# Two chained MLPs behind an attention: six of eight column pairs of x2 @ w2_in as seven block products over both halves of a tile, with streamed weights

### What does this kernel compute?

```
s = softmax(normalize(k).T @ normalize(q) / tau)     # per batch, C x C
x = (v @ s)                                          # B*N = 12032 rows, C = 256
x = (sigmoid(x @ w_gate) * (x @ w_val)) @ w_out      # d_ff 1536
h = x @ w2_in                                        # 256 -> 2048
return (h - tanh(h)) @ w2_out                        # 2048 -> 256
```

### What does the change do?

- The two subs of a tile are now worked together. Of the eight pairs of column blocks of x2 @ w2_in, two are plain products (24 matmuls a pair, as before) and six are seven block products over both subs (21 matmuls). These need four sums of x2 for a tile, split into parts, and for each pair the ScalarE copies and VectorE additions that the first MLP's block products have.
- w2_in is no longer held: both its plain and its summed records are read through the ring, which has five buffers.
- g of the second sub is kept in on-chip memory (`g_kept`), and its eight output steps run one after the other at the end.
- For the first sub the first two of the T sums (`first_t_of`) and the lo parts of g move from VectorE to GpSimd. The two output sums of a tile (`sum_out`) move into the first MLP of the next tile, and the sums of v (`sum_vt`) go to GpSimd.

The order of the instructions on each engine, cut to the core:

```diff
 TensorE
-            def both_subs(t, w, nxt, first=False):
-                for k in range(BOTH):
-                    for e in range(2):
-                        P_(t, k, e, w, first)
-                    if k >= 2:
-                        O(t, k - 2, w, first)
+            def both_subs(t, w, nxt):
+                P_plain(t, 0, w)
...
+                P_plain(t, 1, w)
+                for m in range(PLAIN, PAIRS):
+                    opening_of_p(t, m, w)
+                    opening_of_o(t, m - 2, w)
+                    end_of_p(t, m, w)
+                    end_of_o(t, m - 2, w)
+                if nxt:
+                    opening_of_seam(t, nxt)
+                    opening_of_o(t, PAIRS - 2, w)
+                    end_of_o(t, PAIRS - 2, w)
+                    end_of_gate(t + 1, 0, nxt)
+                    for k in range(PAIRS - 1, BOTH - 1):
+                        opening_of_o(t, k, w)
+                        end_of_o(t, k, w)
+                    opening_of_o(t, BOTH - 1, w)
+                    return
+            def opening_of_p(t, m, w):
+                n, flat = sub_p(t, m), loaded("P", t, m)
+                pe.wait_ge(g_made, g_place(t, m - 1, A_))
+                u_product(p_steps, flat, X2, "M1", w)
...
+                pe.wait_ge(g_made, g_place(t, m - 1, D_))
+                u_product(p_steps, flat, X2, "M5", w)
...
+                pe.wait_ge(g_made, g_place(t, m - 1, B_))
+                u_product(p_steps, flat, X2, "M6", w)
+                pe.wait_ge(g_made, g_place(t, m - 1, C_))
+                u_product(p_steps, flat, X2, "M7", w)
+                pe.wait_ge(p_copied, 2 * n + 1)
+                u_product(p_steps, flat, X2, "M2", w)
+            def end_of_p(t, m, w):
+                n, flat = sub_p(t, m), slot_of("P", t, m)
+                pe.wait_ge(p_summed, 4 * n + 2)
+                u_product(p_steps, flat, X2, "M3", w)
...
+                pe.wait_ge(p_summed, 4 * n + 4)
+                u_product(p_steps, flat, X2, "M4", w)
 GpSimd
             def both_subs(t, w, nxt):
-                for k in range(BOTH):
+                lo_of_x2_t(t, 0, w)
+                lo_of_x2_t(t, 1, w)
+                lo_of_x2_t(t, 2, w)
+                lo_of_x2_t(t, 3, w)
+                if nxt:
+                    lo_of_vt(t, 0)
+                for m in range(1, PAIRS):
+                    first_t_of(t, m - 1, w)
+                    lo_of_g(t, m - 1, w)
+                    lo_of_t(t, m - 1, w)
+                    if nxt and m in VT_AT:
+                        lo_of_vt(t, VT_AT.index(m))
+                first_t_of(t, PAIRS - 1, w)
+                lo_of_g(t, PAIRS - 1, w)
+                lo_of_t(t, PAIRS - 1, w)
+                for k in range(PAIRS, BOTH):
                     lo_of_t(t, k, w)
 VectorE
+                for m in range(PLAIN, PAIRS):
...
+                    add_to_d(p_steps, p_copied, p_summed, n, w, other_summed, other_done, True)
+                    second_t_of(t, m - 1, w)
+                    add_to_c(p_steps, p_summed, n, w, True)
+                    for i in TANH_ORDER:
+                        g_of(t, m, i, w)
...
+                for k in range(PAIRS, BOTH):
+                    first_t_of(t, k, w)
+                    second_t_of(t, k, w)
+                    lo_of_g(t, k, w)
+            def second_t_of(t, k, w):
...
+                if k < PAIRS:
+                    dve.wait_ge(t_first_pool, PAIRS * t + k + 1)
...
+                dve.tensor_tensor(t2, flat[:, W:W + half], t1, ALU.subtract
+                                  ).then_inc(t_second_made, 1)
...
+                dve.tensor_tensor(t4, t2, flat[:, W + half:W + w], ALU.subtract
                                   ).then_inc(t_sums_made, 1)
 ScalarE
+                for m in range(PLAIN, PAIRS):
+                    hold_p(t, m, w)
+                    hi_of_g(t, m - 1, w, fold)
+                    tanh_of(t, m, A_, w, nxt)
+                    hi_of_t(t, m - 1, w)
...
+                    tanh_of(t, m, D_, w, nxt)
+                    tanh_of(t, m, B_, w, nxt)
+                    tanh_of(t, m, C_, w, nxt)
+                hi_of_g(t, PAIRS - 1, w)
+                if nxt:
+                    hold_seam_gate(t, nxt)
+                hi_of_t(t, PAIRS - 1, w)
+                for k in (PAIRS, PAIRS + 1):
+                    hi_of_g(t, k, w)
+                    hi_of_t(t, k, w)
+                for n in range(4):
+                    copy_m(t, 0, w, n)
+                for k in range(PAIRS + 2, BOTH):
+                    hi_of_g(t, k, w)
+                    hi_of_t(t, k, w)
+                    if nxt and k == PAIRS + 3:
+                        sigmas(pair_no(t + 1, 0), 0, nxt, t)
```

More of the change, by code:

```diff
@@ L165, in attn_two_mlp_kernel @@
             u_stage = sb("u_stage", [P, WCOLS], F32, stages)
-        with ExitStack() as between_o:
-            m_copy_b = sb("m_copy_b", [P, 4 * W], F32, between_o)
-            held = sb("held", [P, 3, W], F32, between_o)
         g2_middle = sb("g2_1", [P, 2 * PRODUCTS * (W // 2)], F32R)
+        with ExitStack() as between_x:
+            m_copy_a = sb("m_copy_a", [P, 4 * W], F32, between_x)
+            raw_hi = sb("raw_hi", [P, KC, W], F32R, between_x)
+            sb("x2_gap", [P, W], F32, between_x)
+            m_copy_b = sb("m_copy_b", [P, 4 * W], F32, between_x)
+            raw_lo = sb("raw_lo", [P, KC, W], F32R, between_x)
+        x2_hi, x2_lo = pair("x2", [P, PRODUCTS, W])
+        with ExitStack() as early_g:
+            qk_in = sb("qk_in", [P, BUFS, 2, CB, C], F32, early_g)
+            sq_sum = sb("sq_sum", [P, 2, CB, C], F32, early_g)
+        with ExitStack() as between_g:
+            g1_hi, g1_lo = pair("g1", [P, 4, W], between_g)
+            v_t = sb("v_t", [P, 8, W], F32, between_g)
+        with ExitStack() as start_of_p:
+            sb("g_gap", [P, 6 * W], F32, start_of_p)
+            v12_hi, v12_lo = pair("v12", [P, W], start_of_p)
+        g_kept = sb("g_kept", [P, PAIRS, 2 * W])
+        with ExitStack() as early_f:
+            logits = sb("logits", [P, KC, C], F32, early_f)
+            expd = sb("expd", [P, KC, C], F32, early_f)
+            ssq = sb("ssq", [P, C + KC], F32, early_f)
+            root = sb("root", [P, C + KC], F32, early_f)
+            norm = sb("norm", [P, C + KC], F32, early_f)
+            neg_max = sb("neg_max", [P, KC], F32, early_f)
+            exp_sum = sb("exp_sum", [P, KC], F32, early_f)
+        func_out = sb("func_out", [P, 4, W])
+        t_even = sb("t_even", [P, 4, W // 2])
+        v_in = sb("v_in", [P, KC, TB, Q])
+        t_odd = v_in[:, :, :, :].rearrange("p h j c -> p (h j c)").rearrange(
+            "p (n c) -> p n c", n=4)
+        out_sb = sb("out_sb", [P, KC, TB, Q])
+        held = sb("held", [P, 3, W])
+        att = sb("att", [P, KC, C])
+        att_t_hi, att_t_lo = pair("att_t", [P, KC, C])
+        ident = sb("ident", [P, P])
+        ones = sb("ones", [P, P])
         ssq_kept = sb("ssq_kept", [P, C + KC])
+        late_max = sb("late_max", [P, KC])
+        late_sum = sb("late_sum", [P, KC])
         tau_inv = sb("tau_inv", [P, 2])
@@ L351, in attn_two_mlp_kernel @@
             cut = slice(f, f + WCOLS // KC)
-            pieces.append((rows[:, :, cut], win_hi[:, :, cut], win_lo[:, :, cut]))
+            pieces.append((rows[:, :, cut], None, None))
         rows = w2_out.rearrange("(a p) c -> p a c", p=P)
@@ L532, in load_o, with load_p @@
+            def load_p(t, m, first=False):
+                if m < PLAIN:
+                    if first and m == 0:
+                        sp.wait_ge(plain_stored, 16)
+                    load_ring("P", t, m, w2_plain[m], 4 * C)
+                    return
+                if first and m % 2 == 0:
+                    sp.wait_ge(comb_stored[m // 2 - 1], 16)
+                load_ring("P", t, m, w2_sums[m - PLAIN])
             def load_o(t, k, first=False):
                 if first and k % 2 == 0 and k < PAIRS:
-                    sp.wait_ge(comb_stored[k // 2], 16)
@@ L535, in load_o @@
[L535 to L546, removed]
+                    sp.wait_ge(comb_stored[P_COMBS + k // 2], 16)
@@ L547, in rest_of_tile @@
+                load_ring("O", t, k, w2_sums[SUMMED + k % PAIRS])
+            def rest_of_tile(t, b, nxt, b_next, first=False):
+                for m in range(PAIRS):
+                    load_p(t, m, first)
+                    if m == 0 and not first:
                         load_d(t, U_PAIRS - 1)
+                    if m >= 2:
+                        load_o(t, m - 2, first)
                 if nxt:
-                    sp.wait_ge(o_made, BOTH * t + O_OF.index(NEXT_G - SLOTS) + 1)
                     if b_next != b:
@@ L613, in _ @@
             sp.wait_ge(first_up_made, 4 * J1)
-            rest_of_tile(0, 0, W, W, 0, first=True)
+            rest_of_tile(0, 0, W, 0, first=True)
             for t in range(1, TILES_BATCH - 2):
@@ L748, in lo_of_pair, with first_t_of, lo_of_g @@
```

(199 more changed lines are left out.)

842 lines of the change are left out of this document (423 added, 419 removed).

### What did one profiled run look like?

One profiled execution on the slowest core, in us unless ns is written; L12 is line 12 of the kernel. 1 busy time (PEld: TensorE's weight loads), 2 busy tenths in 40 slices (PEclk: granted clock), 3 DMA queues, 4 the chain that ended last, 5 costly groups with the idle time before them and its releaser, 6 DMA issues.

```text
span 2195.3 us, 33637 instructions
## 1 busy us (share of the span) xinstructions
PE 2185.5 (100%) x11680; PEld 1912.0 (87%) x11680; DVE 1542.1 (70%) x2933; ACT 1284.6 (59%) x2344; POOL 1168.0 (53%) x978
## 2 busy tenths in 40 slices
PE   9999999999999999999999999999999999999998
PEld 8888988888888898899998898888888888889998
DVE  6869865865875776686686586586586677578566
ACT  5645664665665565566565465466466456556555
POOL 1675654564564464465365365356356446446435
PEclk9999999999999999999999999999999999999999
DMA  9868575476376357457557457446536636635645
GB/s 340 296 213 302 183 231 194 141 227 214 129 228 221 127 173 229 161 179 226 198 196 214 181 173 231 163 149 211 190 135 203 197 133 207 201 124 178 241 141 155
DMA packets 275721, 430.03 MB, mean 196 GB/s; under 512 B 199392, under 2 KB 206816, under 8 KB 275552
## 3 DMA queue, kind: packets, MB, share of 16 engines
q1 hardware_dynamic: 267712, 398.81, 55.4%
q0 software_dynamic: 5264, 27.27, 3.3%
q10 hardware_dynamic: 2576, 1.80, 0.3%
HBM read 382.99 MB, written 44.83 MB: 195 GB/s over the span
## 4 chain that ended last, share of the span: by engine, by line
PE 99%; DMA 0%; SPq 0%; DVE 0%; issue 0%; ACT 0%; DVEq 0%
PE up L1652 54%; PE x_acc L1652 21%; PE acc L1652 19%; PE x_acc L1678 4%; SPq L418 0%; DMA ring<-u_records 0%; DMA qk_in<-in_k 0%; PE acc L1703 0%; DVE out_sb L1499 0%; ACT m_copy_a L1199 0%; PE x_acc L1711 0%; PE acc L1711 0%; PE x_acc L1687 0%; PE acc L1687 0%; DVE m_copy_b L1511 0%
## 5 line engine op out<-in xcount | busy, mean ns | idle before, releaser
L756 POOL TENSOR_TENSOR g<-t_sums,g 128x512 fp32r<-128x512 f32 (+1 forms) x384 | 502.4, 1325 | 369.8 <-ACT g L1053 369.6
L746 POOL TENSOR_TENSOR g_lo<-func_out,g_hi 128x512 fp32r<-128x512 f32 (+1 forms) x253 | 313.5, 1269 | 552.9 <-ACT g_hi L988 552.9
L1652 PE MATMUL up<-vt_hi,ring 128*128 128x512 f32 (+1 forms) x1848 | 561.9, 385 | 0.0
L1652 PEld LDWEIGHTS up<-vt_hi,ring 128*128 128x128 f32 x1848 | 347.1, 188 | 62.5
L1652 PE MATMUL up<-vt_lo,ring 128*128 128x512 f32 (+1 forms) x924 | 356.9, 386 | 0.4 <-DMA ring<-u_records 0.3
L1372 DVE TENSOR_TENSOR held<-up,held 128x512 f32<-128x512 f32 (+1 forms) x132 | 89.7, 679 | 352.9 <-PE up L1652 352.9
L1053 ACT ACTIVATE g<-t_sums 128x512 fp32r<-128x512 f32 (+1 forms) x384 | 237.9, 620 | 159.2 <-DVE t_sums L1456 158.9
L1652 PE MATMUL x_acc<-g,ring 128*128 128x256 f32 (+1 forms) x2280 | 303.0, 282 | 0.0
L1652 PE MATMUL up<-x_lo,in_w_hi 128*128 128x512 f32 (+1 forms) x768 | 297.8, 388 | 0.0
L1652 PE MATMUL up<-x_hi,in_w_lo 128*128 128x512 f32 (+1 forms) x768 | 297.3, 387 | 0.0
L1652 PE MATMUL up<-x_hi,in_w_hi 128*128 128x512 f32 (+1 forms) x768 | 295.9, 385 | 0.0
(11 more groups left out here) (264 smaller groups left out, 3636.9 us busy)
## 6 DMA issues: line engine op xcount, KB each, us to landing
ring<-w_sums SPq DMA_DIRECT2D x192, 896.0 KB, 4.6
ring<-u_records SPq DMA_DIRECT2D x132, 896.0 KB, 6.0
d_ring<-d_records SPq DMA_DIRECT2D x70, 512.0 KB, 6.4
qk_in<-in_q SPq DMA_DIRECT2D x29, 384.0 KB, 4.3
u_records<-g POOLq DMA_DIRECT2D x12, 896.0 KB, 10.6
out_rows<-out_sb SPq DMA_DIRECT2D x160, 64.0 KB, 2.0
qk_in<-in_k SPq DMA_DIRECT2D x26, 384.0 KB, 5.3
v_in<-in_v SPq DMA_DIRECT2D x144, 64.0 KB, 2.4
```

Of the source, the lines that this page charges most:

```text
L746: pool.tensor_tensor(g1_lo[:, i, tail(w)], func_out[:, i, 0:w], g1_hi[:, i, tail(w)].bitcast(F32), ALU.subtract).then_inc(g_lo_made, 2 if ...
L756: pool.tensor_tensor(lo[:, cut, half_tail(half)], t_sums[:, first - T1:first - T1 + 2, 0:half], hi[:, cut, half_tail(half)].bitcast(F32), ...
L1652: mm = pe.matmul(psum, a, b, start=start and n == 0, stop=stop and n == 2, skip_group_check=shared_bank)
```

### How fast was the old version?

| | before |
|---|---|
| time, median of 3 | 2198.18 us |
| profiled execution: span | 2195.3 us |
| TensorE (PE) busy | 2185.5 us, 11680 matmuls |
| VectorE (DVE) busy | 1542.1 us |
| ScalarE (ACT) busy | 1284.6 us |
| GpSimd (POOL) busy | 1168.0 us |
| granted TensorE clock | 0.9 or more of full speed in every slice |
| chain that ended last | PE 99% |
| idle of PE put down to a wait | 3.7 us for the first input, 0.3 us for a ring buffer |

### What was predicted before the run?

TensorE was taken to bound the kernel; 15 us lost for 4 us gained gave 11 us a tile, taken as 9 to 10 us for overlap, about 112 us in all: 2310 us, between 2240 and 2375 us.

### What happened to the run time?

The edit cost 18.9% of the run time.

With the change the kernel takes 2613.52 us (median of 4 runs, 2611.82 to 2615.1), against 2197.88 us before in the same comparison: a ratio of 1.189, 95% interval 1.187 to 1.190. It is 416 us slower, and lies far above the forecast range of 2240 to 2375 us.

The account below looks back on a forecast made before the run.

Parts of the forecast that it names:

- What bounds, and what the change removes: Whole kernel: TensorE bounds it, busy 2185.5 of 2195.3 us; 18 matmuls fewer a tile save 4.0 us, 47 us over 12 tiles.
- The direction and the kind of reason: Whole kernel: slower, chance 0.87, because engines that had slack do not keep up and GpSimd's gaps become TensorE's.
- three places: In each tile: the second pair's T sums, each later pair, and the end; together 15 us lost for 4 us gained.
- the price of VectorE's T operations: VectorE between M6's end and M4 in each later pair: the T operations were counted as 2 x 0.42 us.
- The second pair's T sums make M4 of the first block-product pair some 8 us late: VectorE's second_t_of, ahead of M4's additions, waits for GpSimd's first_t_of, queued behind other work; M4 starts some 8 us late.
- 3.6 us of VectorE against 3.0 us of TensorE between M6 and M4, 0.6 to 0.9 us lost five times a tile: Each later pair: VectorE needs 3.6 us and handoffs, TensorE has 3.0 us of other work; 4 us lost over five times.
- At the end of a tile 3 us lost by the pace of GpSimd and by ScalarE's copies: Output steps: TensorE 2.33 us each, GpSimd 2.41 us; ScalarE puts sum copies and sigmoids between its 1.05 us splits; 3 us.
- These gaps partly hide one another: Over a tile: the three losses overlap in part, so 11 us a tile was taken as 9 to 10 us.

### Why was the prediction wrong?

**What bounds, and what the change removes: right, but nearly without weight.** The prediction said that TensorE bounds the kernel and that 216 fewer matmuls are worth 47 us. The matmuls went. But TensorE's idle time went from 9.8 to 341.2 us, a rise of seven times what they should save. One size was off a little: the forecast took half of 0.222 us for a matmul of 256 columns, and 21 of them took 2.51 us, 0.120 us each.

**The direction and the kind of reason: right.** It said that the engines which had slack would not keep up, at three places, and forecast 2310 us. Measured were 2613.5 us, so the loss was 416 us and not 112 us.

**The step that failed: the price of VectorE's T operations.** The sum put `second_t_of` at 2 x 0.42 us, the mean of an operation of that shape in the kernel before, and had no term for a wait between VectorE and GpSimd inside an operation. The operation priced there had one input in PSUM. With g held in on-chip memory both inputs lie there, and the first of the two then took 1.3 to 2.5 us on average, because it waited until the GpSimd operation under way had ended: 168 of the 192 began beside one, and each ended 0.25 to 0.29 us after it. With operations of the same shape and time that read one input, in all steps, the kernel took 2366.9 us: so this wait is 247 us of the 416 us, the main cause of the outcome. With the one-input operations in the output steps of the second sub alone the kernel was 140 us faster, with those in the first sub's steps alone 105 us (one run each). Without the wait the time is just inside the upper end of the forecast range of 2240 to 2375 us, but the loss is still 169 us and not 112 us.

The Trainium skill states the rule, on the page "SBUF — State Buffer", section "Who interferes with whom": "A DVE instruction with two SBUF inputs contends with a GpSimd instruction that reads SBUF". The trace agrees: 1.45 us for an operation of 0.42 us that began 0.68 us after a GpSimd operation of 1.84 us, and 0.42 us for the one that reads one input. The trace of before had a case of it as well, in a place where it cost nothing:
```profile
L1475 DVE TENSOR_TENSOR v_t<-v_t 128x512 f32<-128x512 f32 x44 | 61.9, 1406 | 0.0
```
The sums of v, both inputs in on-chip memory, took 1406 ns where an operation of the same 512 elements with an input in PSUM took 691 ns. All 44 began beside a GpSimd operation and ended 0.55 us after it. That row should have been asked for before a price was put on an operation whose inputs the change moves.

**The second pair's T sums make M4 of the first block-product pair some 8 us late: right in place, and part of it in cause.** TensorE waited there for 3.8 us (g of the second pair) and 3.7 us (M4), together close to the forecast, but partly by luck: with one-input operations 2.2 and 3.2 us were left, so 2.1 us a tile were the wait for GpSimd. With GpSimd's lo parts of v cut to nearly nothing, 45 us more of the total went, so GpSimd's backlog there is real.

**3.6 us of VectorE against 3.0 us of TensorE between M6 and M4, 0.6 to 0.9 us lost five times a tile: right as a mechanism, too small.** The wait was 1.62 us in each. About 1 us of it was the wait for GpSimd; with it gone 0.57 us were left, just under the low end of the forecast. With the two operations of `second_t_of` cut to 8 columns as well these waits vanished, and the kernel took 44 us less.

**At the end of a tile 3 us lost by the pace of GpSimd and by ScalarE's copies: wrong.** An output step of the second sub took 4.43 us, where GpSimd's split needs 2.41 us and TensorE's matmuls 2.51 us, because VectorE's operation and GpSimd's split ran in turn; with one-input operations it took 2.63 us. TensorE's wait of 5.3 us a tile for the copies was mostly a consequence, not a second cause: with one-input operations it fell from 63.4 to 18.2 us in all, and moving the copies a step earlier then brought nothing (2374.4 us against 2366.9 us).

**"These gaps partly hide one another": not so for the main cause.** Its two halves add up (140 + 105 against 247 us). For the gaps that the forecast named this was not tested. And the gaps cost more than their length: the mean granted clock fell from 1.000 to 0.957, partly at 1.2 GHz in the stretches around the longer gaps of each tile. The forecast had no term for it. The trace allows an estimate: TensorE was busy for 172 us at the lower level, where matmuls of 256 columns started 213 ns apart against 120 ns elsewhere. At the faster pace that work takes 75 us less, so the clock accounts for most of the 83.5 us of added busy time. Why the rest of the busy time did not fall by the 47 us of the missing matmuls was not tested.

**What stays.** Without the wait for GpSimd the change still loses 169 us to before. 89 us of these went with the two cuts (GpSimd's lo parts of v, the two small operations of the first sub). The other 80 us are idle time of TensorE, 89.7 us against 9.8 us before. The largest waits in it are 26.8 us for the last addition ahead of M4, 13.3 us for the copies of the output sums and 7.4 us for g of the second pair; no experiment took them apart. In the steady part two plain steps took 2 x 5.26 = 10.5 us before. A block-product pair and the output step kept for the end took 9.21 + 4.43 = 13.6 us after, 8.17 + 2.63 = 10.8 us without the wait, and 7.65 + 2.63 = 10.3 us with the small operations cut too. The three matmuls saved in a pair are worth 3 x 0.222 = 0.67 us, and that leaves room for very little.

### What carries over to other kernels?

When a change moves an operand from PSUM to on-chip memory, VectorE's price for the operation is no longer that of its shape: look for a row with the same kinds of inputs, while GpSimd runs. Count a VectorE operation with two on-chip inputs and a GpSimd operation that reads on-chip memory as work of one engine. Do so above all where one operation releases work on both engines, since that work then starts together each time, as here behind GpSimd's `first_t_of`. And on an engine that is busy to 99%, a saving of 2% asks that each chain behind it keep its slack, step by step, not on average: VectorE was at 70% both before and after, and with the wait taken out at 66%.

### What did the runs show of the hardware?

- A VectorE operation that waits for GpSimd in this way shows as busy, not as idle: 2474 ns on average for a 256-element operation that takes 0.42 us alone. TensorE's list of waits names what stands behind it (the copies `m_copy_a`, the split `lo_of_t`, the last addition ahead of M4) and not this operation; the mean duration by shape shows it.
- GpSimd paid little: in the kernel with the change its splits of 1024 elements took 2.53 us on average where one of VectorE's two-input T sums or lo parts began beside them, and 2.40 us where none did.
- A reduction over an axis of length one ran at the speed of a subtraction: 256, 512 and 768 elements in 0.42, 0.68 and 0.95 us.
- After waits of 1.6 us once in 9.2 us the granted clock stayed at 1.00; around the second of two waits of 3.8 and 3.7 us within 14 us it was 0.66 on average for 10 us. At the lower level matmuls of 256 columns started 213 ns apart, at the higher one 120 ns (medians).
